# A three-stage kernel (attention, dense MoE layer, routed experts): products without use at the start, written-out batches, keys first, down products in halves

## The chip, the cores and the metric

One core of one Trainium2 chip. The metric is the device time of one execution in microseconds (us), as the median of several runs. The engines are TensorE (PE; its weight loads are listed apart as PEld), VectorE (DVE), ScalarE (ACT), GpSimd (POOL) and the queue that issues most transfers (SP). Each runs its own stream of instructions and waits on semaphores.

## The reference

Three stages follow one another. Cut to what matters:

```python
# attention with a feature map; q, k, v: 4 batches x 8 heads x 576 rows x 64
def phi(x):
    proj = np.einsum('bhsd,df->bhsf', x, w_phi)            # 64 -> 128 features
    proj = proj - np.max(np.abs(proj), axis=-1, keepdims=True)
    return np.concatenate([np.exp(proj), np.exp(-proj)], axis=-1)
kv = np.einsum('bhsf,bhsd->bhfd', phi(k), v);  z = phi(k).sum(axis=2)
x = (phi(q) @ kv) / (phi(q) . z + 1e-6)                    # rows: 2304 x 512
# dense layer
xn = x / rms(x) * rms_g;  x = (silu(xn @ w_gate) * (xn @ w_val)) @ w_out   # 512 -> 1536 -> 512
# one of 8 experts for each row
logits = x @ w_gate2 + modality_bias[modality_id];  e = argmax(logits)
out = softmax(logits)[e] * (relu(x @ w1[e]) @ w2[e])        # 512 -> 1024 -> 512
```

## The kernel before

**Attention** runs over 4 batches. The 576 rows of a batch are 5 tiles of keys and 5 of queries: four full tiles of 128 rows and a tail of 64, in which two halves of the heads share the 128 partitions. A step `u` is 0 to 4 for keys, 5 to 9 for queries. For each step PE transposes the rows (`transpose_raw`, into the bank psT), ScalarE copies them to featT_hi (`evac_raw`) and VectorE writes the rest to featT_lo (`raw_rest`); PE projects with 12 products (`project`, 6 in a tail) into two banks psP; VectorE takes the maxima (`largest`) and subtracts them into phi (`subtract`); ScalarE takes two exponentials (`exps`). For keys PE then sums over keys and values into the three banks psKV (`sum_kv`), for queries it transposes phi and forms the numerators in psX, and VectorE divides. featT and phi have two buffers each (`u % 2`), psT and psP one.

The code is written by hand, per engine. In `attention_tensor.batch` the step u runs `project(u + 2)`, then `sum_kv(u)` or the query work, then `transpose_raw(u + 4)`, across the border of the batches. Before the first batch stand the steps 0 and 1 by hand. Batch 0 and batch 3 are written out; batches 1 and 2 are a loop (`Fori`) on PE, ScalarE, VectorE and SP alike. SP issues the first loads: keys 0, w_phi (twice), then keys and values in turn, then queries; a full tile of keys, values or queries is 256 KB, a w_phi load 32 KB. GpSimd meanwhile fetches the dense layer's weights in pieces of 384 KB into `stage` and splits each into a high and a low part.

**The dense layer** runs over 6 blocks of 384 rows; its code is not changed, apart from what follows. The router's logits of the last block are 12 products in plain F32 (`route_logits`, L1106), behind which PE does the up products of step 1 and then `route_before`, which waits for the expert choice that VectorE makes from the logits.

**The experts** run over tiles of 128 rows, 20 here, each with one expert. In step s PE does the 24 up products (`up`, into psG and psV), the transposes of the next rows (`transpose_row`), the 24 down products of tile s - 1 (`down`, 3 high and low combinations times 8 parts of the hidden values, into the one bank psY = psO[2]), and the transposes of its own hidden values (`transpose_h`). ScalarE copies those to h_hi in two halves, VectorE writes h_lo in two halves, and `finish` scales the result of tile s - 1 to y. Of the last tile the down products alone remain (`last`). `half` is a table entry that PE reads into a register: which of two weight buffers holds the expert.

## Time and profile before

| | |
|---|---|
| time, median of 3 runs | 950.85 us (950.01 to 951.85) |
| the profiled execution | 950.07 us, its span 948.3 us |
| PE busy | 914.5 us, 96% |
| VectorE, ScalarE, GpSimd busy | 51%, 38%, 13% |
| attention, dense layer, experts | to about 217, 683 and 948 us |

A timeline row has its start in us, its length in us, the engine, the line, the operation with output and input, and how many instructions it merges; in brackets how long the engine idled before it and what released it. A plain F32 product appears as two records. The granted clock of PE has two levels, 2.4 and 1.2 GHz; the page's row on it says 1.00 for the first 17 us whatever the products' lengths, so lengths are read there.

### The profile page before, as it was taken

Reading aid. Unit: us, or ns where it says so; the run is one execution under the profiler, and the core shown is the slowest. Engines: PE = TensorE matmul, PEld = TensorE weight load, DVE = VectorE, ACT = ScalarE, POOL = GpSimd, SP = SyncE. Lnnn points to the kernel's source line nnn. Section 1 sums busy time; section 2 is a strip of 40 time slices with the busy share of each in tenths; the row PEclk is TensorE's granted clock in tenths of the full one; section 3 lists DMA queues with packets and bytes.
Section 4 is the critical chain, followed back from the end, with each engine's and each line's share of the span. In section 5 each row is a group of like instructions: output and inputs, shape, how many; then the busy total and the mean of one; then the engine's idle time right before and its main releaser. Section 6 shows DMA issues by size and latency. Waiting matters only on the chain. (4 is left out here: it accounts for less than half of the span.)

```text
span 948.3 us, 20573 instructions
## 1 busy us (share of the span) xinstructions
PE 914.5 (96%) x6916; PEld 827.0 (87%) x6917; DVE 484.6 (51%) x1165; ACT 361.6 (38%) x575; POOL 124.9 (13%) x168
## 2 busy tenths in 40 slices
PE   5999889999999999999999999999999999999994
PEld 4999889989999999999999999999888888888883
DVE  4777757765343742734543564374474524345421
ACT  3676737683233132123122223212343423344320
POOL 6770000000000010010001001001132122122220
PEclk8999989999999999999999999999999999999998
DMA  9965343103310020010010002001523314543310
GB/s 226 215 181 119 86 93 94 58 36 106 90 56 23 1 68 1 0 67 0 0 54 13 0 0 67 1 1 35 200 69 138 120 43 153 190 133 132 125 46 21
DMA packets 87082, 72.53 MB, mean 76 GB/s; under 512 B 66011, under 2 KB 66271, under 8 KB 87016
## 3 DMA queue, kind: packets, MB, share of 16 engines
q1 hardware_dynamic: 81800, 54.79, 20.6%
q0 software_dynamic: 5216, 16.84, 5.6%
q8 instruction: 44, 0.72, 0.4%
q14 instruction: 22, 0.18, 0.1%
HBM read 126.52 MB, written 14.82 MB: 149 GB/s over the span
## 5 line engine op out<-in xcount | busy, mean ns | idle before, releaser
L1293 ACT ACTIVATE silu<-psG 128x384 f32<-128x384 f32 x72 | 35.4, 492 | 259.5 <-PE psV L1073 259.5
L1440 DVE TENSOR_TENSOR hid<-psV,silu 128x384 f32<-128x384 f32 x72 | 40.1, 557 | 175.4 <-ACT silu L1293 175.4
L1073 PE MATMUL psG<-xT_hi,first_chunks 128*128 128x384 f32 x576 | 124.8, 338 | 0.1
L1073 PEld LDWEIGHTS psG<-xT_hi,first_chunks 128*128 128x128 f32 x576 | 103.0, 188 | 5.0 <-issue 0.2
L1073 PE MATMUL psV<-xT_hi,last_chunks 128*128 128x384 f32 x432 | 98.8, 337 | 0.0
L1089 PE MATMUL psO<-wo_hi,hT_hi 128*128 128x512 f32 x216 | 85.3, 395 | 0.0
L1089 PE MATMUL psO<-wo_hi,hT_lo 128*128 128x512 f32 x216 | 85.3, 395 | 0.0
L1089 PE MATMUL psO<-wo_lo,hT_hi 128*128 128x512 f32 x216 | 84.7, 392 | 0.0
L1073 PEld LDWEIGHTS psV<-xT_hi,last_chunks 128*128 128x128 f32 x432 | 77.9, 188 | 0.0
L987 POOL DMA_INDIRECT token_list<-token_i,slot_i x18 | 17.6, 976 | 433.5 <-DVE slot_i L1492 429.8
L1442 DVE TENSOR_TENSOR hT_lo<-hid,hT_hi 128x384 fp32r<-128x384 f32 x72 | 40.2, 559 | 51.4 <-ACT hT_hi L1300 51.4
L1073 PE MATMUL psG<-xT_lo,first_chunks 128*128 128x384 f32 x288 | 61.7, 335 | 0.0
L565 DVE TENSOR_TENSOR phi<-psP,mx 128x512 f32<-128x512 f32 (+1 forms) x80 | 49.3, 634 | 18.7 <-PE psKV L374 8.5
L1300 ACT CAST hT_hi<-hid 128x384 fp32r<-128x384 f32 x72 | 36.8, 512 | 50.1 <-DVE hid L1440 43.2
L336 PE MATMUL psP<-w_hi,featT_hi 128*128 128x256 f32 x144 | 46.3, 321 | 5.7 <-DVE phi L565 3.1
L1402 ACT CAST h_hi<-psO 128x512 fp32r<-128x512 f32 x40 | 21.5, 591 | 79.2 <-PE psO L1208 79.2
L544 DVE TENSOR_REDUCE mx<-psP 128x4 f32<-128x512 f32 (+1 forms) x80 | 47.4, 628 | 8.3 <-PE psP L336 8.3
L1073 PEld LDWEIGHTS psG<-xT_lo,first_chunks 128*128 128x128 f32 x288 | 51.3, 188 | 0.0
L1089 PEld LDWEIGHTS psO<-wo_hi,hT_lo 128*128 128x128 f32 x216 | 40.5, 188 | 8.8
L1682 DVE TENSOR_SCALAR y<-psO,gate_now 128x512 f32<-128x512 f32 x20 | 15.0, 749 | 62.6 <-PE psO L1221 61.3
L1089 PEld LDWEIGHTS psO<-wo_lo,hT_hi 128*128 128x128 f32 x216 | 40.6, 188 | 6.6
L1089 PEld LDWEIGHTS psO<-wo_hi,hT_hi 128*128 128x128 f32 x216 | 40.6, 188 | 6.3
(240 smaller groups left out, 1893.2 us busy)
## 6 DMA issues: line engine op xcount, KB each, us to landing
raw_weights<-in_moe_w_dram SPq DMA_DIRECT2D x42, 2048.0 KB
routed_rows<-x SPq DMA_DIRECT2D x6, 774.0 KB, 4.4
row_tile<-attn_rows SPq DMA_DIRECT2D x6, 768.0 KB, 5.4
k_nat<-in_k_dram SPq DMA_DIRECT2D x16, 256.0 KB, 4.3
v_one<-in_v_dram SPq DMA_DIRECT2D x16, 256.0 KB, 4.9
q_nat<-in_q_dram SPq DMA_DIRECT2D x16, 256.0 KB, 4.0
attn_rows<-x_out SPq DMA_DIRECT2D x16, 256.0 KB, 2.2
stage<-in_moe_w_gate_dram POOLq DMA_DIRECT2D x8, 384.0 KB, 5.2
```

Of the source, the lines that this page charges most:

```text
L336: mm = nc.tensor.matmul(psP[bank][:, place * 256:place * 256 + 256], x[:, u % 2, hp, :], w[:, :, :].rearrange("p a f -> p (a f)"), start=( ...
L544: nc.vector.tensor_reduce(mx[:, u % 2, n * hb:n * hb + n], psP[hb][:, 0:n * FEAT].rearrange("p (h f) -> p h f", h=n), AX.X, ALU.max, apply ...
L565: nc.vector.tensor_tensor(phi[:, u % 2, n * hb:n * hb + n, 0, :], psP[hb][:, 0:n * FEAT].rearrange("p (h f) -> p h f", h=n), mx[:, u % 2, ...
L987: pool.indirect_dma_start(out=g.token_list[:, :], out_offset=bass.IndirectOffsetOnAxis(ap=slot_i[:, t:t + 1], axis=0), in_=token_i[:, t:t ...
L1073: mm = nc.tensor.matmul(bank[:, 0:BLK], w[k][:, f * P:(f + 1) * P], x[:, k, :], start=(n == 0), stop=(n == PARTS * KT - 1))
L1089: mm = nc.tensor.matmul(psO[t][:, :], h[:, f % 2, t * P:(t + 1) * P], w[:, f, :], start=(f == 0 and n == 0), stop=(f == NF - 1 and n == PA ...
L1293: nc.scalar.activation(silu[:, f % 2, :], psG[f % 2][:, 0:BLK], ACT.Silu).then_inc(silu_done, 1)
L1300: nc.scalar.copy(hT_hi[:, f % 2, :], hid[:, f % 2, :]).then_inc(hid_hi, 1)
L1402: nc.scalar.copy(h_hi[:, n * 4:(n + 1) * 4, :].rearrange("p k t -> p (k t)"), psHT[n][:, :]).then_inc(ht_hi, 1)
L1440: nc.vector.tensor_tensor(hid[:, f % 2, :], psV[f % 2][:, 0:BLK], silu[:, f % 2, :], ALU.mult).then_inc(hid_done, 1)
L1442: nc.vector.tensor_tensor(hT_lo[:, f % 2, :], hid[:, f % 2, :], hT_hi[:, f % 2, :].bitcast(F32), ALU.subtract).then_inc(hid_lo, 1)
L1682: nc.vector.tensor_scalar(y[:, r, :], psY[:, :], gate_now[:, :], None, ALU.mult).then_inc(y_done, 1)
```

## The change

- PE gets `keep_running(n)`: n products of kvf with itself into psKV[2], whose result nobody reads. Two stand before anything else (they wait for a memset of kvf on VectorE, ahead of its other memsets), one before and one behind projection 2.
- The first batch's tiles 1 and 2 are transposed into psKV[0] and psKV[1] (`raw_bank`) and tile 1 is projected into psX (`proj_bank`), with fewer waits; in steps 0 and 1 the order on PE is another, and on ScalarE and VectorE tile 2's copy and rest come earlier.
- PE's four batches are written out. The loops of the other engines stay.
- SP loads keys 0 and 1 first, then w_phi, keys 2 and 3, values 0 and 1, the keys' tail, and then values and queries in turn. GpSimd waits for keys 2 ahead of its first weights.
- `down` runs in two halves of the hidden values, with `transpose_h` of the next tile between them, and into two banks by turns; VectorE's `finish` moves between the two halves of h_lo.
- The router's logits are formed for 64 rows at a time. GpSimd gets drains around its index writes.

```diff
                 def attention_sync(sp):
                     load_k(sp, 0, 0)
+                    load_k(sp, 0, 1)
                     for r in range(2):
                         sp.dma_start(w_blk[r * D:(r + 1) * D, r, :], w_phi[:, :]).then_inc(wphi_in, 16)
-                    for j in range(1, NJ):
-                        load_k(sp, 0, j)
-                        load_v(sp, 0, j - 1)
-                    load_v(sp, 0, NJ - 1)
-                    for j in range(NJ):
+                    load_k(sp, 0, 2)
+                    load_k(sp, 0, 3)
+                    load_v(sp, 0, 0)
+                    load_v(sp, 0, 1)
+                    load_k(sp, 0, TAIL)
+                    for j in range(2, NJ):
+                        load_v(sp, 0, j)
+                        load_q(sp, 0, j - 2)
+                    for j in range(NJ - 2, NJ):
                         load_q(sp, 0, j)
...
+                    pool.wait_ge(k_in[2], 16)
                     for n, (src, hi, lo) in enumerate(pieces[:2]):
                         pool.dma_start(stage[:, n, :], src).then_inc(stage_in[n], 16)
...
+                    def keep_running(n):
+                        for _ in range(n):
+                            nc.tensor.matmul(psKV[2][:, :], kvf[:, 0:P], kvf[:, 0:512], start=True, stop=True)
+
...
                         for u in range(NU):
                             j = u % NJ
+                            if first_batch(b) and u == 0:
+
+                                keep_running(1)
+                                project(b, u + 2)
+                                keep_running(1)
+                                sum_kv(b, j)
+                                transpose_raw(b, u + 4)
+                                continue
+                            if first_batch(b) and u == 1:
+
+                                sum_kv(b, j)
+                                project(b, u + 2)
+                                transpose_raw(b, u + 4)
+                                continue
...
+                    pe.wait_ge(idle_set, 1)
+                    keep_running(2)
                     pe.wait_ge(const_ready, 1)
-                    transpose_raw(0, 0)
-                    transpose_raw(0, 1)
+                    for u in range(3):
+                        transpose_raw(0, u)
                     pe.wait_ge(w_parts, 2)
                     project(0, 0)
-                    transpose_raw(0, 2)
                     project(0, 1)
                     transpose_raw(0, 3)
-                    batch(0, 1)
-                    with pe.Fori(1, B - 1) as b:
-                        batch(b, b + 1)
-                    batch(B - 1, None)
+                    for b in range(B):
+                        batch(b, b + 1 if b + 1 < B else None)
...
             for t in range(TB):
                 for k in range(KT):
-                    mm = nc.tensor.matmul(psM[:, t * E:(t + 1) * E], x2T[:, k, t * P:(t + 1) * P], router[:, k, :],
-                                          start=(k == 0), stop=(k == KT - 1))
+                    for at_row in range(0, P, P // 2):
+                        mm = nc.tensor.matmul(psM[at_row:at_row + P // 2, t * E:(t + 1) * E],
+                                              x2T[:, k, t * P + at_row:t * P + at_row + P // 2], router[:, k, :],
+                                              start=(k == 0), stop=(k == KT - 1))
...
-        def down(s):
+        def down(s, r, n):
             half = pe.value_load(table_i[0:1, HALF, bass.ds(s, 1)], min_val=0, max_val=1)
-            pe.wait_ge(ht_lo, s * 2 + 2)
-            pe.wait_ge(lo2, (s + 1) * PIECES)
-            if not at(s, 0):
-                pe.wait_ge(y_done, s)
-            i = 0
-            for h, w in ((h_hi, w2_hi), (h_hi, w2_lo), (h_lo, w2_hi)):
-                for k in range(NF2):
-                    mm = nc.tensor.matmul(psY[:, :], h[:, k, :], half_of(w, half, k, slice(None)), start=(i == 0), stop=(i == PARTS * NF2 - 1))
-                    i += 1
+            pe.wait_ge(ht_lo, s * 2 + n + 1)
+            if n == 0:
+                pe.wait_ge(lo2, (s + 1) * PIECES)
+                if at(s, 1):
+
+                    pe.wait_ge(slots_done, NBLK)
+                if not before(s, 2):
+                    pe.wait_ge(y_done, s - 1)
+            for i, (h, w) in enumerate(((h_hi, w2_hi), (h_hi, w2_lo), (h_lo, w2_hi))):
+                for k in range(n * NF2 // 2, (n + 1) * NF2 // 2):
+                    mm = nc.tensor.matmul(psY[r][:, :], h[:, k, :], half_of(w, half, k, slice(None)),
+                                          start=(i == 0 and k == 0), stop=(i == PARTS - 1 and k == NF2 - 1))
             mm.then_inc(down_done, 1)
...
             transpose_row(s + 1, 1 - r)
-            down(s - 1)
+            down(s - 1, 1 - r, 0)
             transpose_h(s)
+            down(s - 1, 1 - r, 1)
```

How this moves the instructions, at three places. PE from its start before (psT: transposes of keys, psP: projection):

```order
2 L322 MATMUL psT<-ident,k_nat 128x128 [waits k_in0,const_ready]
3 L322 MATMUL psT<-ident,k_nat 128x128 x3
4 L322 MATMUL psT<-ident,k_nat 128x128 [waits t_rest,k_in1]
5 L322 MATMUL psT<-ident,k_nat 128x128 x3
6 L336 MATMUL psP<-w_hi,featT_hi 128x256 [waits t_rest,w_parts]
```

and in the change:

```order
2 L329 MATMUL psKV<-kvf 128x512 [waits idle_set]
3 L329 MATMUL psKV<-kvf 128x512
4 L342 MATMUL psT<-ident,k_nat 128x128 [waits k_in0,const_ready]
5 L342 MATMUL psT<-ident,k_nat 128x128 x3
6 L342 MATMUL psKV<-ident,k_nat 128x128 [waits k_in1]
7 L342 MATMUL psKV<-ident,k_nat 128x128 x3
8 L342 MATMUL psKV<-ident,k_nat 128x128 [waits k_in2]
9 L342 MATMUL psKV<-ident,k_nat 128x128 x3
10 L356 MATMUL psP<-w_hi,featT_hi 128x256 [waits t_rest,w_parts]
```

Two products without use come first, three tiles are transposed ahead of the first projection, and those of keys 1 and 2 wait for their load alone.

PE at the end of its batch loop before, with the numerators (psX) of the tail ahead of the jump; the rows behind it are batch 3, the loop's target is the same projection of a tile 2:

```order
516 L411 MATMUL psX<-kvf,phiT 64x65 [waits qt_evac]
517 L411 MATMUL psX<-kvf,phiT 64x65 x3
518 L451 REGISTER_ALU
519 L451 COMPARE_AND_BRANCH
520 L336 MATMUL psP<-w_hi,featT_hi 128x256 [waits sub_done,t_rest]
```

In the change no branch stands in PE's stream between its start and the dense layer's loop:

```order
678 L431 MATMUL psX<-kvf,phiT 64x65 x3
679 L431 MATMUL psX<-kvf,phiT 64x65 [waits qt_evac]
680 L431 MATMUL psX<-kvf,phiT 64x65 x3
681 L431 MATMUL psX<-kvf,phiT 64x65 [waits qt_evac]
682 L431 MATMUL psX<-kvf,phiT 64x65 x3
683 L356 MATMUL psP<-w_hi,featT_hi 128x256 [waits sub_done,t_rest]
684 L356 MATMUL psP<-w_lo,featT_hi 128x256
685 L356 MATMUL psP<-w_hi,featT_lo 128x256
```

So PE goes from the tail's numerators straight to the next projection in all three places.

PE in a step of the experts before, with the last down products (psO<-w_hi,h_lo) and the transposes of the hidden values:

```order
2055 L1221 MATMUL psO<-w_lo,h_hi 128x512
2056 L1221 MATMUL psO<-w_hi,h_lo 128x512 x8
2057 L1207 REGISTER_ALU [waits ht_lo]
2058 L1208 MATMUL psO<-ident,expert_hid 128x128 [waits relu_done]
2059 L1208 MATMUL psO<-ident,expert_hid 128x128 x3
```

and in the change:

```order
2231 L1263 MATMUL psO<-w_hi,h_lo 128x512 x4
2232 L1246 REGISTER_ALU [waits ht_lo]
2233 L1247 MATMUL psO<-ident,expert_hid 128x128 [waits relu_done]
2234 L1247 MATMUL psO<-ident,expert_hid 128x128 x3
2235 L1246 REGISTER_ALU
2236 L1247 MATMUL psO<-ident,expert_hid 128x128 [waits relu_done]
2237 L1247 MATMUL psO<-ident,expert_hid 128x128 x3
2238 L1252 TENSOR_LOAD table_i
2239 L1252 ISA x2
2240 L1253 REGISTER_ALU
2241 L1263 ISA [waits ht_lo]
2242 L1263 MATMUL psO<-w_hi,h_hi 128x512
```

The transposes move from behind the down products to their middle, and the second half reads its table entry again.

## Rows read from the trace of the kernel before

**Rows 1.** The page, busy time and share of the span, with instruction counts.

```profile
PE 914.5 (96%) x6916; PEld 827.0 (87%) x6917; DVE 484.6 (51%) x1165; ACT 361.6 (38%) x575; POOL 124.9 (13%) x168
```

**Rows 2.** Who waited for whom: PE, us in total, times, longest.

```profile
PE psT L322 <- DMA k_nat<-in_k_dram: 6.4, 2, 4.2
PE psP L336 <- issue: 5.4, 2, 2.8
PE psP L336 <- DVE phi L565: 3.1, 6, 1.2
```

**Rows 3.** Timeline of the first 8 us: start, length, engine, operation, idle before.

```profile
4.15 1.09 PE L322 MATMUL psT<-ident,k_nat 128*128 128x128 f32 x4 [4.15 <-DMA k_nat<-in_k_dram]
...
4.39 0.41 ACT L513 CAST w_hi<-w_blk 128x256 fp32r<-128x256 f32 x1 [1.74 <-DMA w_blk<-in_w_phi_dram]
...
5.27 0.58 ACT L461 CAST featT_hi<-psT 128x512 fp32r<-128x512 f32 x1 [0.48 <-PE psT L322]
5.89 0.69 DVE L536 TENSOR_TENSOR featT_lo<-psT,featT_hi 128x512 fp32r<-128x512 f32 x1 [0.64 <-ACT featT_hi L461]
...
7.53 1.12 PE L322 MATMUL psT<-ident,k_nat 128*128 128x128 f32 x4 [2.29 <-DMA k_nat<-in_k_dram]
```

**Rows 4.** Timeline of the first tiles: subtractions, an exponential, two projections' ends, sum 2.

```profile
11.72 1.28 DVE L565 TENSOR_TENSOR phi<-psP,mx 128x512 f32<-128x512 f32 x2
...
13.03 1.06 ACT L469 ACTIVATE phi<-phi 128x1024 f32<-128x1024 f32 x1 [3.76 <-DVE phi L565]
...
18.31 0.55 PE L336 MATMUL psP<-w_hi,featT_hi 128*128 128x256 f32 x1 [1.17 <-DVE phi L565]
...
20.80 0.41 PE L336 MATMUL psP<-w_hi,featT_lo 128*128 128x256 f32 x1
...
24.85 0.36 PE L336 MATMUL psP<-w_hi,featT_hi 128*128 128x256 f32 x1
...
26.24 0.28 PE L336 MATMUL psP<-w_hi,featT_lo 128*128 128x256 f32 x1
...
29.88 2.09 PE L374 MATMUL psKV<-v_one,phi 128*64 128x65 f32 x64
```

**Rows 5.** Timeline of PE: the tail's sum over keys in batches 0 to 3.

```profile
37.94 1.55 PE L358 MATMUL psKV<-v_one,phi 128*64 128x130 f32 x24
...
85.50 1.55 PE L358 MATMUL psKV<-v_one,phi 128*64 128x130 f32 x24
...
140.97 1.55 PE L358 MATMUL psKV<-v_one,phi 128*64 128x130 f32 x24
...
188.53 1.55 PE L358 MATMUL psKV<-v_one,phi 128*64 128x130 f32 x24
```

**Rows 6.** Timelines: VectorE between batches 0 and 1, and at the jump; PE behind it.

```profile
68.68 0.16 DVE L583 TENSOR_SCALAR den<-psX 64x8 f32<-64x8 f32 x1 [0.40 <-PE psX L411]
...
116.24 0.16 DVE L583 TENSOR_SCALAR den<-psX 64x8 f32<-64x8 f32 x1 [0.40 <-PE psX L411]
...
122.03 0.58 PE L336 MATMUL psP<-w_lo,featT_hi 128*128 128x256 f32 x1 [2.83 <-issue]
```

**Rows 7.** Timeline around the router's logits of the last block.

```profile
689.05 2.85 PE L1106 MATMUL psM<-router,x2T 128*128 128x8 f32 x24 [0.22 <-ACT x2T L1304]
...
697.00 0.18 DVE L1462 TENSOR_TENSOR small<-few,desc 128x24 f32<-128x24 f32 x1
...
697.33 0.31 PE L1114 MATMUL psM<-small,upper 128*128 128x24 f32 x2
```

**Rows 8.** The chain's last full down products, then the timeline of the last tile.

```profile
922.18 5.60 PE psO L1221 x24
...
928.04 0.75 DVE L1682 TENSOR_SCALAR y<-psO,gate_now 128x512 f32<-128x512 f32 x1 [4.44 <-PE psO L1221]
928.25 1.07 ACT L1402 CAST h_hi<-psO 128x512 fp32r<-128x512 f32 x2 [5.37 <-PE psO L1208]
...
930.50 2.13 PE L1221 MATMUL psO<-w_hi,h_hi 128*128 x8 [1.86 <-DVE h_lo L1703]
```

More of the change, by code:

```diff
@@ L207, in first_batch, with raw_bank, proj_bank @@
                     return isinstance(b, int) and b == 0
+                def raw_bank(b, u):
+                    return psKV[u - 1] if first_batch(b) and 1 <= u <= 2 else psT
+                def proj_bank(b, u, n):
+                    return psX[:, n] if first_batch(b) and u == 1 else psP[n]
                 def load_k(eng, b, j):
@@ L790, in dense_and_expert_phase @@
     psHT = [psO[0], psO[1]]
-    psY = psO[2]
+    psY = [psO[2], psM]
     wo_in = sems("wo_in", 2)
@@ L1255, in _, with last @@
         pe.wait_ge(tab_early, 1)
-        steps_loop(pe, step, lambda s, r: down(s - 1))
+        def last(s, r):
+            for n in range(2):
+                down(s - 1, 1 - r, n)
+        steps_loop(pe, step, last)
     def pieces(w, half, c):
```

47 lines of the change are left out of this document (27 added, 20 removed).

## The prediction

> **What bounds the kernel now.** I read the page's busy shares first, then the list of what TensorE (PE) waited for, then the timelines around those waits. PE is busy for 96% of the span [rows 1], and the chain that ends last is PE nearly throughout, so a change counts only if it takes time from PE. The waits are short and lie in few places: two for keys by DMA, two of kind "issue" (5.4 us), six for subtractions (3.1 us) [rows 2]. The reader should see three places. First, the start: the first sums over keys and values that run undisturbed (tile 2) begin at 29.88 us [rows 4], after waits and after a stretch in which products of 256 columns take 0.41 us, not 0.28: the granted clock there is half, 1.2 for 2.4 GHz. Second, the one backward jump of PE's batch loop, near 118 us [rows 6]. Third, the last tile, where PE waits 1.86 us for the rest of the hidden values [rows 8].
>
> **Written-out batches.** The tail tile's sum over keys starts at 37.94, 85.50, 140.97 and 188.53 us in the four batches [rows 5]. From batch 0 to 1 and from 2 to 3 that is 47.56 us, from 1 to 2 it is 55.47. The work is the same; only the middle interval holds the jump. Its price is 55.47 - 47.56 = 7.91 us: two stalls of kind "issue", 2.83 us the longer, and products at 1.2 GHz behind them [rows 2, 6]. Written out, PE goes through batch 2 as it went through batches 1 and 3, both on code met for the first time and neither with such a stall. **Gain 7.9 us.** ScalarE and VectorE keep their loops and jump at the same place. After its jump VectorE starts the tail's denominators at 116.24, after 0.40 us idle; without one, in the batch before, at 68.68, after the same 0.40 [rows 6]. So their jumps are not late here, but what stands further behind them in the loop is covered by PE's stall today, and this is a rival below. Bounds: 4.9 (one 3 us stall of another engine surfaces) to 7.9.
>
> Trace first: PE stalls at its jump and VectorE shows nothing at its own [rows 6]. The Trainium skill, "Runtime: NRT & Kernel Launch", section on instruction fetch mechanics, says that a taken branch stalls when its target is outside the instructions held, and that PE holds more of them than the others. PE's body is many times VectorE's, so by that rule too the stall is PE's alone.
>
> **The first tiles.** I walk through the new order with durations from rows; "hi" is ScalarE's copy (0.58), "lo" VectorE's rest (0.69) [rows 3], two maxima or two subtractions are 1.28 each, an exponential is 1.06, a projection of 12 products is 1.67 at 2.4 GHz (24.85 to 26.52) and 2.90 at 1.2 (18.31 to 21.21), a sum over 64 records is 2.09 [rows 4].
> - Keys 0 came at 4.15 and keys 1 at 7.53, behind w_phi and beside values and two weight pieces [rows 3]. Now keys 0 and 1 go first and GpSimd's weights wait for keys 2. The trace has no row with keys alone; about 1 us for each 256 KB (estimate) puts keys 1 near 5.2, w_phi near 5.5 (4.39 before), keys 2 near 6.5, keys 3 near 8. Bounds: w_phi at 4.9 to 6.5.
> - Transposes 0 wait behind two products without use. Such a product is plain F32, 128 rows, 512 columns, in no row before. Nearest: 24 records of 130 columns in halves take 1.55 us [rows 5]; four make one full-width product, 0.26 us for 130 columns, so 1.0 for 512 at 2.4 GHz and 2.0 at 1.2 if the halves run side by side, half of it if one after the other. Allowing 0.15 us a product for pipelining, I take 0.85 and 1.7: the two run from about 1.5 to 4.9, transposes 0 end near 6.0. w_hi ends near 5.95, so they cost little; with 2.0 it is 0.6 later.
> - hi 0 ends 6.6, lo 0 7.3, lo 1 8.0. Tiles 1 and 2 have banks of their own, so their transposes wait for keys alone. PE has then been busy since 1.5, and I take 2.4 GHz from here. Projection 0 runs 7.4 to 9.0, projection 1 (into psX) to 10.5 with no wait for the subtractions.
> - Maxima 0 end 9.7; hi 2 9.65, lo 2 10.4; subtractions 0 end 11.7; maxima 1 13.0, subtractions 1 14.3. ScalarE: exponentials 0 to 13.95, hi 3 to 14.5, exponentials 1 to 16.7.
> - PE: transposes 3, one product without use (to 11.9), projection 2 (needs the subtractions of 11.7) to 13.4, the other (to 14.2), sum 0 from 14.2 (exponentials 13.95) to 16.3, transposes 4, sum 1 from 16.8 to 18.9, projection 3 to 20.4. The last two products without use lie in waits for VectorE and ScalarE; at most 0.3 us of them is on the path.
> - Maxima 2 start at 15.2 behind lo 3, subtractions 2 end 17.8; maxima 3 end 21.1, the first half of subtractions 3 at 21.8; projection 4 then, and **sum 2 at 22.9**, where before it is 29.88 [rows 4]. From here PE has no wait before either.
>
> **Gain 7.0 us**, bounds 4 (slow clock until about 12 us, w_phi late) to 8.5. By the same 1 us for 256 KB, doubled from keys 2 on for the weights beside them, values 0 (near 11), keys 4 (14), values 1 (13) and queries 0 (18) land 1 to 4 us before PE wants them. Behind GpSimd's new wait stands the whole weight split; it ends some 5 us later, far ahead of the dense stage that reads it. VectorE's new memset delays only the first transposes' products without use.
>
> **Down products in two halves.** PE's 60 products and transposes of a step stay; the 24 down products take 5.60 us [rows 8]. The transposes of the next hidden values now stand between the halves and a second bank (psM) takes every other result, so the copies h_hi and h_lo have 2.8 us more. In the middle steps PE waits for nothing, so there is nothing to gain. At the end PE waits for h_hi (from 928.25, 0.59 us each) and h_lo behind the last transposes, and restarts at 930.50, after 1.86 us idle [rows 8]. Now 2.8 us of the previous tile's down products fill that; the second h_lo stands behind y of that tile (0.75 + 0.69 us [rows 3, 8]), and is wanted only another 2.8 us later. **Gain 1.9 us**, bounds 1.5 to 2.1.
>
> **Router logits in halves.** 24 records take 2.85 us [rows 7]; 48 at the rate of the half-width sums (2.09 / 64 = 33 ns [rows 4]) take 1.6, 1.3 less. But PE's next product that needs VectorE starts at 697.33, just behind VectorE's last choice, begun at 697.00 and 0.18 long [rows 7], and that chain hangs on the w2 pieces, not on the logits. PE would now wait there: **gain 0.1**, bounds 0 to 1.3. GpSimd's drains stand where it idles: 0.
>
> **Sum.** 7.9 + 7.0 + 1.9 + 0.1 = 16.9 us. The profiled execution took 950.07 us (its span of 948.3 and 1.8 around it), so 933.2. The median of the runs is 0.8 above it, at 950.85, so I predict **934.0**.
>
> **Rivals.**
> - *Another engine's jump surfaces.* With PE on time, a fetch stall of VectorE or ScalarE behind its own jump, hidden until now while both wait for PE, ends last: about 3 us, as one of PE's, so 937. For: nothing before shows those instructions unhidden. Against: the first ones come on time [rows 6].
> - *The clock stays at 1.2 GHz in the first tiles.* Before, that is how 18.31 to 21.21 us ran [rows 4]. Projection 0 alone costs 1.2 us, the whole stretch to 16 us about 3: 935.3 to 937. For: before, waits of one to two microseconds among the first tiles were enough to have it low at 18.31. Against: PE is now busy from 1.5 us on. The Trainium skill, "TensorE: Matmul & The Clock Gate", Part 4, says that transposes do not raise the clock as products do; by it the short products alone would have to, which is where my 3 us loss would come from.
> - *The written-out code does not do what it says*: straight code stalls as the jump did, once. Then 7.9 is lost: 941.9. Against: batches 1 and 3.
> - *Slower than before.* The second half of down reads its table entry anew, behind the transposes. PE's sequencer must run ahead to hide that. If it can't, each of 19 steps gains a gap of one such read; from 16.9 / 19 = 0.9 us a gap the kernel loses, and at 1.3 us it is 934.0 + 24.7 = 958.7. Against: the same read ahead of the up products leaves no gap in the chain today, and the 12 products ahead are still in the queue.
>
> **How the numbers follow.** Chances: my forecast 0.73 (931.5 to 936), clock 0.12, another engine's jump 0.08, code stall 0.03, gaps in steps 0.03, anything else 0.01. Within the forecast the start's bound of 8.5 and the logits' 1.3 give 931.3 at the fast end. The range goes to 938.5 and leaves out the last rivals and some of each edge: **931.3 to 938.5**. A measurement of this kernel tells about 0.2% (1.9 us) from no change. Faster by more 0.95, within it 0.02, slower 0.03.
>
> **What would show it.** Right: the tail sums of the four batches all 47.6 us apart, the first at about 31 us (37.94 before); no "issue" wait of PE near 100 us; sum 2 at 22 to 24 us; products of 0.28 us from about 8 us on; a wait of about 1 us ahead of the router's ranking; steps of 12.4 us and no wait of PE behind the last transposes. Wrong: an interval of 50 us or more between batches 1 and 2; keys or w_phi landing after 7 us; steps longer than 12.5 us.

## The result, and the profile after

| | before | the change |
|---|---|---|
| time, median | 950.93 us (950.01 to 951.85, 4 runs) | 927.32 us (926.97 to 927.87, 4 runs) |
| ratio | | 0.9752, 95% interval 0.9735 to 0.9769 |
| profiled execution, its span | 950.07 us, 948.3 us | 926.97 us, 925.2 us |
| predicted | | 934.0 us, range 931.3 to 938.5 |

The change is 6.7 us faster than predicted, outside the range. The span shrank by 23.1 us; the sum had 16.9.

The page's header line and its busy row, where [rows 1] stood:

```profile
span 925.2 us, 20666 instructions
PE 911.5 (99%) x6948; PEld 821.5 (89%) x6949; DVE 484.5 (52%) x1166; ACT 362.8 (39%) x575; POOL 125.3 (14%) x168
```

What PE waited for, where [rows 2] stood (total us, times, longest):

```profile
PE psP L356 <- DVE phi L598: 2.2, 5, 1.0
...
PE psKV L329 <- DVE kvf L558: 1.5, 1, 1.5
PE psKV L342 <- DMA k_nat<-in_k_dram: 0.7, 1, 0.7
PE psM L1153 <- DVE small L1511: 0.4, 1, 0.4
```

The two waits of kind "issue" on psP are gone, the wait for keys fell from 6.4 to 0.7 us. The wait that I had put ahead of the router's ranking (L1153) is 0.4 us, not 1.

The first tiles, PE's timeline (L329 are the products without use; L394 with 65 columns are the sums over keys and values). It answers to [rows 3, 4]:

```profile
1.51 3.78 PE L329 MATMUL psKV<-kvf 128*128 128x512 f32 x4 [1.51 <-DVE kvf L558]
...
7.12 0.66 PE L342 MATMUL psKV<-ident,k_nat 128*128 128x128 f32 x4 [0.75 <-DMA k_nat<-in_k_dram]
7.54 0.36 PE L356 MATMUL psP<-w_hi,featT_hi 128*128 128x256 f32 x1
...
10.94 1.02 PE L329 MATMUL psKV<-kvf 128*128 128x512 f32 x2
...
14.18 2.09 PE L394 MATMUL psKV<-v_one,phi 128*64 128x65 f32 x64
...
16.58 2.09 PE L394 MATMUL psKV<-v_one,phi 128*64 128x65 f32 x64
...
22.80 2.09 PE L394 MATMUL psKV<-v_one,phi 128*64 128x65 f32 x64
```

The walk had projection 0 at 7.4, sum 0 at 14.2, sum 1 at 16.8 and sum 2 at 22.9 us. They came at 7.54, 14.18, 16.58 and 22.80. Sum 2 is 7.08 us earlier than in [rows 4]; the term was 7.0.

The tail's sums over keys in the four batches, as in [rows 5]:

```profile
30.88 1.55 PE L378 MATMUL psKV<-v_one,phi 128*64 128x130 f32 x24
...
78.46 1.55 PE L378 MATMUL psKV<-v_one,phi 128*64 128x130 f32 x24
...
126.02 1.55 PE L378 MATMUL psKV<-v_one,phi 128*64 128x130 f32 x24
...
173.59 1.55 PE L378 MATMUL psKV<-v_one,phi 128*64 128x130 f32 x24
```

All three distances are 47.6 us. In batch 3 the lead over [rows 5] is 188.53 - 173.59 = 14.94 us; the two terms had 14.9. At the router's logits it is a little less, 689.05 [rows 7] - 674.45 = 14.60 us:

```profile
674.45 1.57 PE L1144 MATMUL psM<-router,x2T 128*64 128x8 f32 x48 [0.23 <-ACT x2T L1353]
```

The end. Of the kernel before, PE's last row and GpSimd's last index write with the span (these rows did not stand among those ahead of the prediction):

```profile
span 948.3 us, 20573 instructions
...
934.34 2.03 PE L1221 MATMUL psO<-w_hi,h_lo 128*128 x8
...
938.27 0.98 POOL L1018 DMA_INDIRECT out_dram<-y,pick_out  x1 [7.38 <-DVE y L1682]
```

and of the change:

```profile
918.38 1.09 PE L1263 MATMUL psM<-w_hi,h_lo 128*128 x4
...
921.31 0.98 POOL L1054 DMA_INDIRECT out_dram<-y,pick_out  x1 [4.37 <-DVE y L1731]
```

PE's last product ended at 936.37 and ends at 919.47: 16.9 us earlier, which is the predicted sum (not with every term at its size, as the last sections say). The last index write started at 938.27 and starts at 921.31, 17.0 earlier. The other 6.1 us lie behind it: from the start of that write to the end of the span it was 10.0 us and is 3.9. The records of GpSimd's sequencer in the two traces (start, length, operation, line) show one instruction there that differs, the drain at the end of the block:

```
before  941.61 0.04 COMPARE_BRANCH L102      after  924.61 0.04 COMPARE_BRANCH L102
before  941.76 6.28 DRAIN          L102      after  924.76 0.22 DRAIN          L102
before  948.09 0.02 EVENT_SEMAPHORE L102     after  925.03 0.02 EVENT_SEMAPHORE L102
```

This drain is not in the kernel's text. The other engines' programs close with one too, of 0.01 to 0.02 us. What the change adds are three drains in GpSimd's code (ahead of the list loop, in it, and in each step of the experts), which I had costed at nothing, because GpSimd idles there. GpSimd's waits show them, each in front of the copy of the indices, and the wait for y became shorter for it:

```profile
POOL out_dram L1054 <- DVE y L1731: 85.3, 17, 7.1
POOL pick_out L1050 <- issue: 76.3, 19, 6.6
```

Before, the first of the two had 158.5 us in 18 waits.

### The profile page after: what moved, and what is told of

It is laid out like the page before. It is cut to its first block and busy times, and to the rows that moved or that the text cites. A ratio compares the mean times of both kernels' runs of the same rounds, so it can differ in the third digit from the quotient of the medians.

```text
span 925.2 us, 20666 instructions
## 1 busy us (share of the span) xinstructions
PE 911.5 (99%) x6948; PEld 821.5 (89%) x6949; DVE 484.5 (52%) x1166; ACT 362.8 (39%) x575; POOL 125.3 (14%) x168
## 5 line engine op out<-in xcount | busy, mean ns | idle before, releaser
L356 PE MATMUL psP<-w_hi,featT_hi 128*128 128x256 f32 x140 | 43.8, 313 | 2.2 <-DVE phi L598 2.2
L516 ACT COPY phiT<-psKV 128x512 f32<-128x512 f32 x72 | 38.2, 593 | 17.1 <-PE psKV L412 16.4
```

The source lines that it names most:

```text
L356: mm = nc.tensor.matmul(proj_bank(b, u, bank)[:, place * 256:place * 256 + 256], x[:, u % 2, hp, :], w[:, :, :].rearrange("p a f -> p (a f)"),
L516: nc.scalar.copy(phiT[:, 2 * g:2 * g + 2, :, :].rearrange("p h c s -> p (h c s)"), bank[:, :]).then_inc(qt_evac, 1)
```

## The experiments

Each kernel is the changed one with the edit named, or the kernel before where it says so. Times are medians. The kernel before, run beside them, took 950.1 to 951.1 us, so differences of less than 1 us between runs of different groups say little; where a trace shows the event itself, that decides.

### GpSimd's drains

**All three drains taken out.**

```diff
-        nc.gpsimd.drain()
         with pool.Fori(0, NBLK - 1) as i:
             list_tokens(i)
-            nc.gpsimd.drain()
...
                 list_tokens(LAST)
-            nc.gpsimd.drain()
```

> The change without its three drains on GpSimd. Theory A: the 6.2 us by which the changed kernel beat the predicted sum are the wait at the end of GpSimd's program, which the drains move to where GpSimd idles. Then GpSimd's time from its last index write to the end of the span is again about 10 us (4 us in the change), the last product of PE ends at the same 919.5 us, and the time is 927.3 + 6.2 = 933.5 us. Theory B: the drains are free and without effect, and the end became shorter by another part of the change (the last store leaves earlier or in another order): 927.3 us, with the end of the span 4 us behind the last index write.

Measured: 932.93 us (932.68 to 933.22), ratio to before 0.9809 (0.9793 to 0.9825). PE ends as in the change, the last write starts as in the change, and the span ends 10.0 us behind it:

```profile
span 931.5 us, 20640 instructions
...
918.55 1.09 PE L1260 MATMUL psM<-w_hi,h_lo 128*128 x4
...
921.47 0.98 POOL L1052 DMA_INDIRECT out_dram<-y,pick_out  x1 [4.38 <-DVE y L1728]
```

The drains are worth 5.6 us in the medians and 6.1 in the traces. Theory A holds, B falls.

**The kernel before with the three drains alone.**

> The kernel before with the three drains alone. Theory A: 950.9 - 6.2 = 944.7 us, with every product of PE where it was (the last down products end near 936.4) and the end of the span 4 us behind the last index write, not 10. Theory B (the drains do nothing by themselves): 950.9 us. Theory C: a drain in a step holds back the next index write or the fetch behind it, so that PE waits in the steps: over 951 us, and a wait of PE for rows of x in the list of waits.

Measured: 944.08 us (943.88 to 944.44), ratio 0.9928 (0.9911 to 0.9944), so 6.3 us faster than the kernel before beside it.

```profile
span 942.2 us, 20599 instructions
...
934.36 2.03 PE L1224 MATMUL psO<-w_hi,h_lo 128*128 x8
...
938.30 0.98 POOL L1020 DMA_INDIRECT out_dram<-y,pick_out  x1 [7.37 <-DVE y L1685]
```

PE's last product and the last write stand where they stood (934.34 and 938.27), only the end is 6.1 us earlier. That the two agree so closely is partly chance: this trace led by 1.4 us until the router, where a lower granted clock (below, under the router's logits) took it back. In the steps, from 710 to 930 us, its distance to the kernel before stays within 0.02 us, so nothing waits for the drains there. The two runs together show the missing term from both sides.

**The drain of the steps alone** (the two of the lists taken out).

```diff
-        nc.gpsimd.drain()
         with pool.Fori(0, NBLK - 1) as i:
             list_tokens(i)
-            nc.gpsimd.drain()
```

> The change with GpSimd's drain in each step of the experts alone, without those of the list loop. Theory A: the wait at the end of GpSimd's program grows with the index writes and transfers since the last drain, so the drains in the steps do all: 927.3 us, 4 us from the last index write to the end of the span. Theory B: it needs the ones of the list loop as well, part of the 6.2 us comes back: 929 to 932 us.

Measured: 927.04 us (926.92 to 927.25), the last drain 0.22 us. The drains of the lists are not needed.

**One drain, ahead of the very last write.**

```diff
-            nc.gpsimd.drain()
...
-        total = steps_loop(pool, step, lambda s, r: put(s - 1, 1 - r, s * 2 + 2))
+        total = steps_loop(pool, step, lambda s, r: (nc.gpsimd.drain(), put(s - 1, 1 - r, s * 2 + 2)))
```

(the two of the lists are out as well)

> The change with one drain alone on GpSimd, ahead of its very last index write, none in the steps and none in the list loop. That drain stands where GpSimd waits for y of the last tile. Theory A: a drain waits for what was started before it, so the last one finds only a single index write behind it whatever came earlier, and the time is 927.2 us, the end of the span 4 us behind the last index write. Theory B: the wait at the end is a price for each write or copy left over many steps, and a drain close to the end takes as long as the final one did (6.3 us); begun at the earliest behind the write before, it ends at about 923 us, behind y of the last tile (921), and 1 to 2 us come back: 928 to 930 us.

Measured: 930.10 us (929.74 to 930.32), ratio 0.9783 (0.9770 to 0.9797). That drain takes 6.60 us and holds back the last write, for which y was ready at 920.5 us:

```profile
915.83 1.01 POOL L1052 DMA_INDIRECT out_dram<-y,pick_out  x1 [9.15 <-DVE y L1728]
923.34 0.18 POOL L1048 COPY pick_out<-picks 128x1 int32 x1 [6.50 <-issue]
924.47 0.98 POOL L1052 DMA_INDIRECT out_dram<-y,pick_out  x1 [0.94 <-POOL pick_out L1048]
```

The write starts 3.2 us later than in the change, and the median is 2.8 us longer. My first expectation (free, 927.2) was wrong, the second (928 to 930) right but for 0.1 us. The price is not one of the end of the program: behind this drain the closing one takes 0.14 us. It is due at the next drain, and here 3.4 of the 6.60 us were covered.

**One early drain, ahead of the first list** (the ones in the loop and in the steps taken out).

> The change with a single drain on GpSimd, ahead of its first index write (at 204 us), none behind it. In the runs so far the last drain of the program, at the end of the block, took 6.28 us wherever no drain stood in GpSimd's program before it, 0.22 us behind the drains of the steps, and 0.14 us behind the one drain ahead of the last write, which itself took 6.60 us. Theory A (it piles up): the drain pays for index transfers started since the one before, so this early drain changes nothing: 6.3 us at the end and 932.9 us. Theory B (once): the first drain of the program pays, whatever lies before it; then the early one pays where GpSimd idles and the time is 927.2 us.

**The drains of the lists alone** (the one in the steps taken out).

> The change with the drains in and ahead of the list loop alone, none in the steps. 45 index transfers follow the last of them, of 60 in all. Theory A in proportion to their number: 6.3 x 45 / 60 = 4.7 us at the end, 931.7 us. Theory A with a ceiling (a few transfers are enough for the whole price): 6.3 us, 932.9 us. Theory B (once): 0.2 us, 927.2 us.

Measured: 932.29 us (931.80 to 932.63) and 930.83 us (930.20 to 930.87), ratios 0.9803 (0.9786 to 0.9819) and 0.9786 (0.9770 to 0.9803). The last drain in each trace, with what GpSimd did since the drain before it:

```
last drain, us   transfers issued by GpSimd since the drain before   us each   kernel
6.28             76 (60 by index, 16 of weights)                     0.083     no drains (before, e1)
4.97             60                                                  0.083     one ahead of the first list (e13)
3.74             47                                                  0.080     lists only (e14)
0.22              3                                                  0.073     steps (the change, e8)
0.14              1                                                  0.14      one ahead of the last write (e11)
```

That it is paid once by the first drain (theory B) falls: 4.97 us are left behind an early one. So does the form of theory A with a ceiling. Over the four larger counts it grows in proportion, about 0.08 us for each transfer that GpSimd issued since the drain before, the plain ones too: the early drain had only the 16 loads of the dense layer's weights ahead of it, and it took 1.31 us off the end, 0.08 for each. My 4.7 us for the lists alone was too high because it divided 6.3 us by the index transfers only, and their number behind the lists is 47, not 45. GpSimd's copies need no share for these rows to agree; no run changed their number alone.

The drains in the middle take longer than this, 9.2 to 10.6 us in the list loop with one to three transfers each and 3.6 to 9.3 in the steps. Most stand less than 2 us behind the start of an index transfer and may wait for it; that was not tested apart, and it does not explain all: the change's first drain in the steps, at 672.11 us, began 15.6 us behind the last transfer and took 3.74 us for four of them. The same drain in e8 had 33 behind it and took 5.01. So the 0.08 us hold for the drains at the end alone. All of the drains in the middle are covered.

### PE's written-out batches

**Batches 1 and 2 as a loop again.**

```diff
-                    for b in range(B):
-                        batch(b, b + 1 if b + 1 < B else None)
+                    batch(0, 1)
+                    with pe.Fori(1, B - 1) as b:
+                        batch(b, b + 1)
+                    batch(B - 1, None)
```

> The change with batches 1 and 2 as a loop on PE again. Theory: the jump costs what it cost before, 7.9 us: the tail sums of batches 1 and 2 are 55.5 us apart and not 47.6, and the time is 927.3 + 7.9 = 935.2 us. Rival: part of the jump's price was that PE had little queued ahead; with nothing else changed there, less than 5 us are lost (under 932.3 us).

Measured: 928.26 us (927.70 to 930.36), ratio 0.9767 (0.9748 to 0.9786). The loop costs 0.9 us, not 7.9:

```profile
78.67 1.55 PE L378 MATMUL psKV<-v_one,phi 128*64 128x130 f32 x24
...
126.25 1.55 PE L378 MATMUL psKV<-v_one,phi 128*64 128x130 f32 x24
```

47.58 us with the jump between them. The rest of the 0.9 us is one wait that the change doesn't have, at the start of the dense stage:

```profile
PE psO L1128 <- ACT hT_hi L1351: 0.9, 1, 0.9
```

So the jump as such had never cost 7.9 us, and my theory was wrong. The rival's bound (under 932.3) held, but e6 below shows another reason than the queue that it named. The sequencer's record of the branch back says 3.43 us in the kernel before and 0.23 us here. The loop's body is 1668 instructions in both, counted as the trace's records of PE, its weight loads and its sequencer. What differs is how many stand ahead of it: by the same count 1695 before and 1708 here, 13 more.

**The kernel before, its loop moved by 15 instructions.**

```diff
                     pe.wait_ge(w_parts, 2)
+                    for _ in range(30):
+                        pe.wait_ge(const_ready, 1)
                     project(0, 0)
```

(two of these waits make one instruction)

> The kernel before with 15 more instructions on PE (repeated waits on a semaphore long set) ahead of its batch loop, and nothing else. The loop stays a loop. In the kernel before the branch back took 3.43 us on PE's sequencer, and a second stall stands two weight loads behind it; with the loop in the changed kernel, whose code ahead of the loop is 13 instructions longer, the same branch took 0.23 us and no second stall follows. Theory (position): what costs 7.9 us is not the jump but where its target lies in PE's code: the target and three instructions behind it are the end of a piece that is no longer held. Moved by 15, the target lies in the next piece, the tail sums of batches 1 and 2 are 47.6 us apart, and the time is 950.4 - 7.9 = 942.5 us, or up to 1 us more for the added waits. The Trainium skill, Runtime: NRT & Kernel Launch, section on instruction fetch mechanics, gives PE 2048 instructions held, in blocks of 256; the loop has 1668, so by that rule it fits in eight blocks or in seven according to where it begins. Rival (state): the jump is cheap in the changed kernel because of what the other engines and the transfers do there at that time; then the moved loop stalls as before and the time is 950.4 us.

Measured: 946.05 us (945.07 to 946.89), ratio 0.9949 (0.9934 to 0.9964).

```profile
85.28 1.55 PE L358 MATMUL psKV<-v_one,phi 128*64 128x130 f32 x24
...
132.86 1.55 PE L358 MATMUL psKV<-v_one,phi 128*64 128x130 f32 x24
```

The distance is 47.58 us; in the kernel before it is 55.47 [rows 5]. Both stalls are gone with the loop still there. The trace leads the kernel before by 8.1 us in batch 2, but ends only 4.4 us ahead. Three things took the rest. Two are waits, 0.88 us for hT_hi as above and 0.82 us for h_lo in one step (no run tells why). The third is the clock, in a window around the router's logits (PEclk is the third column from the end):

```profile
680.00:690.00 10.00, 9.78 (x58) 8.47 (x57) 7.40 (x13) 8.31 (x13) 2.75 (x4) 0.83 0.21 55
```

A granted clock of 0.83 over 10 us is 1.7 us of work lost. In the profiled executions of the kernel before and of the change this window has 1.00. So the theory of the place holds by the trace. The whole kernel gained 5.1 us and not 7.9 by the medians, since the forecast of 942.5 left out what lies behind.

**The loop back and the products without use out.** The code ahead of the loop is then 3 instructions shorter than in the kernel before.

> The change with PE's batches as a loop and without the four products that nobody reads: PE's code ahead of the loop is 16 instructions shorter than in the run with the loop alone, 3 shorter than in the kernel before. The loop alone cost 1.0 us (928.3 us), the products' absence alone 1.8 us (929.1 us), so 930.1 us if they add up. Theory (position): the target is back in the piece that is not held, both stalls return, tail sums of batches 1 and 2 55.5 us apart, 930.1 + 7.9 = 938.0 us. Rival (state): 930.1 us, tail sums 47.6 us apart.

Measured: 935.94 us (935.22 to 936.47), ratio 0.9841 (0.9818 to 0.9865).

```profile
79.90 1.55 PE L378 MATMUL psKV<-v_one,phi 128*64 128x130 f32 x24
...
113.33 0.38 PE L356 MATMUL psP<-w_hi,featT_hi 128*128 128x256 f32 x1 [2.71 <-issue]
113.54 0.28 PE L356 MATMUL psP<-w_lo,featT_hi 128*128 128x256 f32 x1
116.52 0.37 PE L356 MATMUL psP<-w_hi,featT_lo 128*128 128x256 f32 x1 [2.69 <-issue]
...
135.46 1.55 PE L378 MATMUL psKV<-v_one,phi 128*64 128x130 f32 x24
```

The distance is 55.56 us again, with the branch at 3.53 us and two stalls. Their place tells more. In the kernel before the second stall stands behind one product [rows 6], here behind two and a third weight load. The target is a register instruction with a second one behind it, so the stall stands four instructions behind the target before and seven here. As the target here lies 3 earlier, that is the same point of PE's program both times. The position decides, not the state of the other engines.

The Trainium skill, "Runtime: NRT & Kernel Launch", section on instruction fetch mechanics, says that code is fetched in blocks of 256 instructions and that PE holds 2048. If a border of blocks lies where the second stall stands, the loop takes eight blocks where it stalled (begun 4 and 7 instructions ahead of the border) and seven where it did not (9 and 11 behind it). The block of 256 of the Trainium skill fits the traces; its 2048 would be eight blocks, and the loop of eight stalled, so for a jump back seven were usable here (a reading of four kernels, not a measured limit).

### The first tiles

**Without the four products that nobody reads.**

```diff
-                        for _ in range(n):
+                        for _ in range(0):
                             nc.tensor.matmul(psKV[2][:, :], kvf[:, 0:P], kvf[:, 0:512], start=True, stop=True)
```

> The change without the four products that nobody reads (the memset ahead of them stays). Theory A: they hold TensorE's clock at 2.4 GHz in the first tiles. Without them the first projections run at 0.41 us a product, the whole start is about 3 us later, and the time is about 930.3 us. Theory B: what is gained in the first tiles comes from the order of the loads and the added banks; the products only fill waits and cost 0 to 1 us themselves: 926.5 to 927.5 us, with projections of 0.28 us from the first or second tile on.

Measured: 929.11 us (928.85 to 929.59), ratio 0.9771 (0.9755 to 0.9788), 1.8 us slower than the change.

```profile
7.93 0.56 PE L356 MATMUL psP<-w_hi,featT_hi 128*128 128x256 f32 x1
...
11.49 0.41 PE L356 MATMUL psX<-w_lo,featT_hi 128*128 128x256 f32 x1
...
32.51 1.55 PE L378 MATMUL psKV<-v_one,phi 128*64 128x130 f32 x24
```

Projection 0 and the first five products of projection 1 run at 0.41 us a product, which is the lower clock, and the tail sum is 1.6 us later. Theory A is right in kind, its 3 us too high: from 11.7 us on the products take 0.28 us without that help, behind the ones before them that ran without a wait.

**Without the two later ones.**

```diff
-                                keep_running(1)
                                 project(b, u + 2)
-                                keep_running(1)
```

> The change without the two later products that nobody reads, those before and behind projection 2; the two ahead of the first transposes stay. Without all four it was 1.8 us slower. Theory: the first two bring the clock to 2.4 GHz and the later ones only fill waits: 927.2 us, or up to 0.3 us less. Rival: the later two keep the clock there over the waits around projection 2, and most of the 1.8 us is theirs: 928.2 to 929 us, with projections of 0.41 us.

Measured: 927.14 us (926.72 to 927.50), tail sum at 30.98 us (30.88 in the change). The first two products carry all of it; the later two are covered and bring nothing.

**The loads in the old order**, products and banks kept (GpSimd's wait for keys 2 out too).

```diff
                     load_k(sp, 0, 0)
-                    load_k(sp, 0, 1)
...
-                    load_k(sp, 0, 2)
-                    load_k(sp, 0, 3)
-                    load_v(sp, 0, 0)
...
+                    for j in range(1, NJ):
+                        load_k(sp, 0, j)
+                        load_v(sp, 0, j - 1)
```

> The change with SP's first loads in the order of the kernel before and without GpSimd's wait for keys 2; banks, products and written-out batches stay. Theory: the order of the loads is the largest part of the 7.0 us in the first tiles, since keys 1 then come 2 to 3 us later again, and keys 2 and 3 behind values: 3 to 5 us, 930.3 to 932.3 us. Rival: the products cover these waits and the clock stays at 2.4 GHz, so that VectorE's chain of maxima and subtractions ends last, and the loss is under 2 us: below 929.3 us.

Measured: 932.48 us (931.98 to 933.38), ratio 0.9809 (0.9785 to 0.9832), 5.2 us slower than the change.

```profile
7.36 0.66 PE L336 MATMUL psKV<-ident,k_nat 128*128 128x128 f32 x4 [1.79 <-DMA k_nat<-in_k_dram]
...
10.87 1.11 PE L336 MATMUL psKV<-ident,k_nat 128*128 128x128 f32 x4 [2.85 <-DMA k_nat<-in_k_dram]
...
11.99 0.41 PE L350 MATMUL psP<-w_lo,featT_hi 128*128 128x256 f32 x1
...
36.48 1.55 PE L372 MATMUL psKV<-v_one,phi 128*64 128x130 f32 x24
```

Part of the loss is the clock. Ahead of the wait of 2.85 us four transposes take 0.66 us, behind it 1.11, and projection 0 runs at 0.41 us a product although two products without use came first. They did not hold the higher clock over that wait.

**The new loads, but the old first tiles**: one bank for transposes, the old order on three engines, no products.

> The change with the new order of loads and PE's written-out batches, but the first tiles as in the kernel before: one bank for transposes, one pair for projections, the old order on PE, ScalarE and VectorE, and no products without use. Without the products alone the time was 929.1 us. Theory: the extra banks let projection 1 and the transposes of tiles 1 and 2 go ahead of the subtractions, 1.5 to 2.5 us: 930.6 to 931.6 us. Rival: VectorE's chain of maxima and subtractions ends last either way, so the banks bring nothing: 929.1 us. Second rival: with the loads early, the kernel before was held by its one bank alone, so that the banks are worth over 3 us: above 932 us.

Measured: 933.65 us (932.58 to 933.72), ratio 0.9818 (0.9804 to 0.9832), 6.3 us slower than the change.

```profile
16.20 0.63 PE L328 MATMUL psT<-ident,k_nat 128*128 128x128 f32 x4 [2.31 <-DVE featT_lo L540]
17.99 0.55 PE L342 MATMUL psP<-w_hi,featT_hi 128*128 128x256 f32 x1 [1.16 <-DVE phi L569]
...
37.87 1.55 PE L364 MATMUL psKV<-v_one,phi 128*64 128x130 f32 x24
```

This answers more than it was asked. The tail sum is where it was before the change, 37.94 us [rows 5]: keys that come earlier gain 0.07 us by themselves, since the one bank and VectorE behind it end last. Behind these waits the clock is the lower one again (17.99, and 0.41 us a product after it), as it was before. The banks and products without the early keys gain 1.5 us (36.48). Together they gain 7.06 us. Each part alone is nearly worthless, and taking out either costs 5 to 7 us, so the parts can't be added up.

### The experts and the router

**Down in one piece again** (the diff's part on `down`, `finish` and their waits reversed).

```diff
-            down(s - 1, 1 - r, 0)
+            down(s - 1)
             transpose_h(s)
-            down(s - 1, 1 - r, 1)
```

> The change with down in one piece again, in one bank, and y ahead of both parts of h_lo. Theory: only the end of the program is affected, where PE waits 1.9 us behind the last transposes: 927.2 + 1.9 = 929.1 us, steps in the middle as long as before. Rival: the second bank and the earlier transposes also save or cost something in each of the 19 steps: outside 928.6 to 929.6 us, and the distance between two steps differs from 12.4 us.

Measured: 929.76 us (929.49 to 930.98), ratio 0.9782 (0.9768 to 0.9796), 2.4 us slower than the change. The wait of [rows 8] is back, at its old size:

```profile
PE psO L1260 <- DVE h_lo L1742: 1.9, 1, 1.9
```

The trace has one more loss that isn't of this edit, a granted clock of 0.72 from 675 to 680 us and 0.94 in the 5 us behind (1.7 us of work). The steps are 12.43 us apart here, 12.41 in the change (the rows below) and 12.43 in the kernel before. So the halves are worth their 1.9 us at the end and about 0.2 us over all steps of the middle.

```profile
736.25 1.04 PE L1247 MATMUL psO<-ident,expert_hid 128*128 128x128 f32 x8
...
748.66 1.03 PE L1247 MATMUL psO<-ident,expert_hid 128*128 128x128 f32 x8
```

**The router's logits in full width again.**

```diff
-                    for at_row in range(0, P, P // 2):
-                        mm = nc.tensor.matmul(psM[at_row:at_row + P // 2, t * E:(t + 1) * E],
-                                              x2T[:, k, t * P + at_row:t * P + at_row + P // 2], router[:, k, :],
+                    mm = nc.tensor.matmul(psM[:, t * E:(t + 1) * E], x2T[:, k, t * P:(t + 1) * P], router[:, k, :],
```

> The change with the router's logits formed for 128 rows at a time again. Theory: PE's next product that needs VectorE waits anyway, so the halves bring 0.1 us (at most 0.4, the wait that stands there in the change): 927.1 to 927.5 us. Rival (clock): in two of the runs so far, both with logits in full width, 10 us around the logits ran at a granted clock of 0.83, which is 1.7 us lost; if the slender products of the full width bring that on, the profile shows a dip of the granted clock between 675 and 700 us, or the time is up to 1.7 us longer: 928 to 929 us.

Measured: 928.24 us, but 926.99 to 929.99 over five runs, a spread that the change doesn't have. The lowest equals the change. Its profiled execution, the slowest of the five, has the dip:

```profile
675.00:680.00 5.00, 5.00 (x28) 4.52 (x28) 4.44 (x4) 4.98 (x7) 1.92 (x2) 0.68 0.21 55
680.00:685.00 5.00, 5.00 (x16) 3.94 (x15) 3.21 (x15) 1.33 (x3) 0.00 (x0) 0.63 0.35 121
```

5 x 0.32 + 5 x 0.37 = 3.5 us of work at full clock are lost there, and its steps come 3.0 us later than in the change. The spread goes with the clock: from the fastest run to the slowest the mean granted clock of the execution is 1.000, 0.998, 0.997, 0.997 and 0.995. What brings the dip on is inconclusive. Among the profiled executions with full width the dip is in e2 and e5 (0.83 over 10 us) and here, and not in that of the kernel before. Among those with the halves it is in e10, e13 and e14, of the same 1.7 us (0.71 or 0.72 over 5 us and 0.94 or 0.95 over the next), and not in the change nor in nine others. Three of four with full width and three of thirteen with the halves would fit that the slender products help to bring it on, as the rival had it, but so few executions don't show it. The products themselves take 1.57 us where they took 2.85 [rows 7], both at full clock, and the waits behind them take all of it back: the change leads the kernel before by 14.60 us at the logits and again by 14.60 at the next transposes (697.71 against 683.11).

## Why the prediction was wrong, step by step

- **"GpSimd's drains stand where it idles: 0."** This is the step that failed, and it holds the whole miss. The drains do stand where GpSimd idles, and cost nothing there. But they take off the drain that ends the program, which costs 6.28 us behind the last write, in nobody's cover. I had looked at what a drain costs where it is put and not at what it takes from a later one. The gain is 6.1 us in the trace (e1, e2). With it the sum is 16.9 + 6.1 = 23.0, the measured 23.1. The rows to see it were in the profile before: the span ended 10.0 us behind the last row of any engine. I read the end up to PE's and ScalarE's last rows and took what follows as given.
- **The first tiles, 7.0 us.** Measured 7.06 at the tail sum of batch 0 (37.94 to 30.88). The walk held to 0.2 us at the sums. Keys 2 came at 7.12 where I had 6.5. Keys landing after 7 us were on my list of signs of being wrong; here it moved projection 0 by 0.14 us at most. Two products without use took 3.78 us, 1.9 each at the lower clock for my 1.7, and 1.02 for one at the higher for my 0.85. "At most 0.3 us of the later two is on the path" held; they are worth nothing either (e15).
- **Written-out batches, 7.9 us.** The number was right, 7.88 more lead from batch 0 to batch 3 (14.94 - 7.06), but the reason was not, so it was right by luck. I took 55.47 - 47.56 as the price of a backward jump; it was the price of the place where the loop lay, its first four instructions ahead of the point of the second stall. With the changed start the loop would lie 13 instructions later, and there the jump costs nothing (e3). Seven of the 7.9 us would have come from the longer start alone; written out, the batches have no jump that could lie badly, and gain 0.9 us over a loop that lies well. Nor did my sentence follow that by the rule which I cited the stall is PE's alone: by the 2048 instructions that the Trainium skill, "Runtime: NRT & Kernel Launch", section on instruction fetch mechanics, gives PE, a body of 1668 fits and would not stall.
- **Down in halves, 1.9 us, and logits, 0.1.** The lead grew from 14.94 in batch 3 to 16.9 at PE's last product, 1.96 for my 2.0, but the parts differ from mine. It first fell to 14.60 through the dense layer, which I had at nothing; the logits brought 0.0; the steps brought 0.2 (12.41 us each for 12.43); and the end brought 2.1 for my 1.9. That the sum agrees is partly luck. The second read of the table entry leaves no gap.
- **The rivals.** The one on the clock was right in its mechanism and wrong in its condition: without the products, projection 0 and a part of projection 1 do run at 1.2 GHz, which costs 1.8 us (e4) and not 3, and the two early products prevent it. The transposes of three tiles that stand ahead in e4, with waits between them, had not raised the clock, as that rival had it. That another engine comes late behind PE's cured jump was seen as 0.88 us at the dense stage's start, in e3 and e5 but not in the change. Why ScalarE is on time in the change stays open. Straight code did not stall, and no gaps came into the steps.
- **The range.** It held only mis-sizings of the terms I had. A part of the change costed at nothing had no bounds, although the trace of before had no drain in the middle of GpSimd's program and so could not price one.

## What to carry to other kernels

Look at what lies between the last row of any engine and the end of the span; here 6 of 948 us were the closing drain of GpSimd, and drains in stretches where GpSimd idles longer than they take moved them off the end. When a backward jump shows waits of kind "issue", first move the loop by a few instructions and compare, before its body is written out: on PE 15 instructions ahead of it took away the whole 7.9 us in that place, as unrolling did. Parts that wait for each other, here early keys and free banks, must be judged together, since either of them alone measured as nearly nothing.

## What the runs showed that I had not expected

- The closing drain of GpSimd costs about 0.08 us for each transfer that GpSimd issued since its last drain, long landed or not: 6.28, 4.97, 3.74 and 0.22 us for 76, 60, 47 and 3 of them. A drain put just ahead of the last write took 6.60 us for 75. Drains further ahead do not follow this rate.
- PE's branch back took 3.43 us in the kernel before, 3.53 us with the loop 3 instructions earlier, and 0.23 us with it 13 or 15 later. In the first two a second stall of 2.7 to 2.8 us follows, at the same instruction of the program both times.
- Between 675 and 695 us, in the passage from the dense stage to the experts, the granted clock fell in six of the 17 profiled executions and not in the others. It is 1.7 us of work in five of them and 3.5 in one, which is more than several edits here are worth, and no row explains it.
